# Attention scores with the decay bias folded into a 67-row product, and value products in two groups

## The diff under test

The running sums of a head become three rounded parts of 576 values, which go to a table in memory. For each pair a second copy of k's high part is made by DMA into a tile of its own (kcum, 67 rows: 64 of k high, 3 of the running sums); q low has 64 rows and three rows of ones below them, so that the product with q low carries the bias. The separate bias product and its selector go; the mask becomes one product for both heads of a unit, in the rounded 32-bit type instead of bf16. The queries come from memory in the order in which the products want them, so that GpSimd has three operations per pair instead of five. The value products of tiles 0 and 1 are issued after unit 3, those of tiles 2 and 3 after unit 6.

```diff
-VALUES_AFTER = {1: (0,), 2: (1,), 4: (2, 3), 6: (4, 5)}
+VALUES_AFTER = {3: (0, 1), 6: (2, 3, 4, 5)}
-CUM_STEPS = 12
+CUM_STEPS = 8
...
+            def load_kcum(p, par):
+                e.wait_ge(prep_step, PREP * p + 1)
+                e.dma_start(kcum[par][0:D, :, :].bitcast(f32), kst[par][0:D, :, :].bitcast(f32))\
+                    .then_inc(kcum_loaded[par], 16)
+                e.dma_start(kcum[par][D:KR, :, :].bitcast(f32),
+                            cum_dram[bass.ds(2 * p, 2), :, :].rearrange("h c s -> c h s"))\
+                    .then_inc(kcum_loaded[par], 16)
...
             for c in range(2, FT):
                 load_w0(c)
+                if c == 3:
+                    e.wait_ge(cum_step, CUM_STEPS)
+                    e.dma_start(cum_dram, cparts[:, :, :].bitcast(f32)).then_inc(cum_stored, 16)
             load_k(1, 1)
+            e.wait_ge(cum_stored, 16)
+            load_kcum(0, 0)
...
+                load_kcum(p + 1, 1 - par)
...
-                e.tensor_tensor(main(q), rm, ones(512), ALU.mult).then_inc(prep_step, 1)
-                e.tensor_tensor(tail(q), rt, ones(TAIL), ALU.mult).then_inc(prep_step, 1)
-                e.wait_ge(prep_step, count + 3)
-                e.tensor_tensor(main(l), rm, main(q).bitcast(f32), ALU.subtract).then_inc(prep_step, 1)
-                e.tensor_tensor(tail(l), rt, tail(q).bitcast(f32), ALU.subtract).then_inc(prep_step, 1)
+                e.tensor_tensor(q[:, :], qraw[:, :], ones(QW), ALU.mult).then_inc(prep_step, 1)
+                e.wait_ge(prep_step, count + 2)
+                e.tensor_tensor(l[0:D, :], qraw[0:D, :], q[0:D, :].bitcast(f32), ALU.subtract)\
+                    .then_inc(prep_step, 1)
-            step(e.memset(sel[:, :], 0.0))
-            for part in range(3):
-                ins = (e.affine_select(out=sel[:, :]...
...
-                        e.matmul(o, q[:, cols], k[:, c, 0:w], start=True, stop=False)
-                        e.matmul(o, l[:, cols], k[:, c, 0:w], start=False, stop=False)
-
-                        e.matmul(ps[:, SBANK[u], col + w - P:col + w], identb[:, :], maskd[:, :],
-                                 start=False, stop=False)
-                        mm = e.matmul(o, sel[:, bass.ds(p * 256 + 128 * c, P)], cum3[:, VOFF[t]:VOFF[t] + w],
-                                      start=False, stop=True)
+                        e.matmul(o, q[:, cols], k[:, c, 0:w], start=(n == 0), stop=False)
+                        e.matmul(o, l[0:KR, cols], kc[0:KR, c, 0:w], start=False, stop=False)
+                    diagonal = ps[:, SBANK[u], 0:heads * w].rearrange("p (c n) -> p c n", c=heads)[:, :, w - P:w]
+                    mm = e.matmul(diagonal, identr[:, :], maskd[:, :, :].broadcast_to([P, heads, P]),
+                                  start=False, stop=True)
...
-                for j in range(last + 1):
-                    for c in range(2):
-                        x = first[c] + P * j
-                        mm = e.matmul(ps[64 * c:64 * c + 64, OB, P * last:P * last + P], v[:, c, j, :],
-                                      pT[:, x:x + P], start=(j == 0), stop=(j == last))
+                for t in sorted({t for t, _ in first}):
+                    for j in range(t + 1):
+                        for c in range(2):
+                            x = first[t, c] + P * j
+                            mm = e.matmul(ps[64 * c:64 * c + 64, OB, P * t:P * t + P], v[:, c, j, :],
+                                          pT[:, x:x + P], start=(j == 0), stop=(j == t))
...
-            def cum_tiles():
-                for t in range(QT + 1):
-                    w = min(P * (t + 1), S)
-                    ins = e.tensor_scalar(rel[:, VOFF[t]:VOFF[t] + w], cum[:, 0:w], cum[:, w - 1:w], None,
-                                          ALU.subtract)
-                link(ins)
-
             def cum_part(part):
-                if part == 0:
-                    e.wait_ge(pool_step, 6)
-                link(e.tensor_copy(cb[:, :], rel[:, :]))
-                link(e.tensor_copy(cum3[32 * part:32 * part + 32, :], cb[:, :]))
-                if part < 2:
-                    link(e.tensor_tensor(rel[:, :], rel[:, :], cb[:, :], ALU.subtract))
+                link(e.tensor_copy(cparts[:, part, :], cum[:, :]))
+                if part < CR - 1:
+                    link(e.tensor_tensor(cum[:, :], cum[:, :], cparts[:, part, :].bitcast(f32), ALU.subtract))
...
                 if c == 2:
-                    cum_tiles()
-                if 3 <= c < 6:
-                    cum_part(c - 3)
-                if c == 2:
+                    for part in range(CR):
+                        cum_part(part)
+                if c == 4:
                     k_lo(0, 0)
```

More of the change, by code:

```diff
@@ L22 @@
 HALF = S // 2
-VOFF = [0, 128, 384, 768, 1280]
-VALL = VOFF[-1] + S
-QW = 2 * 512 + 4 * TAIL
+QMAIN = [0, 512 + 3 * TAIL]
+QTAIL = [512, 512 + TAIL]
+QW = 2 * S + TAIL
+CR = 3
+KR = D + CR
 CHUNK = 1024
@@ L59 @@
 PTW = RT + P
-PREP = 5
+PREP = 3
 EARLY = 5
-CUM_STEPS = 12
+CUM_STEPS = 8
 TB = 4
@@ L69, with attention_mlp @@
 RB = 7
-def attention_mlp(nc, qT, kT, v_main, v_tail, s_in, w3T, w_out1, w12, w_in, w_out2, g, w3o_dram, out):
+def attention_mlp(nc, qT, kT, v_main, v_tail, s_in, w3T, w_out1, w12, w_in, w_out2, g, w3o_dram, cum_dram, out):
     f32, f32r, bf16 = mybir.dt.float32, mybir.dt.float32r, mybir.dt.bfloat16
@@ L90, in attention_mlp @@
         ident = sb(ctx, "ident", [P, P])
-        identb = sb(ctx, "identb", [P, P], bf16)
+        identr = sb(ctx, "identr", [P, P], f32r)
         g_sb = sb(ctx, "g_sb", [P, FT, 1])
@@ L116, in attention_mlp @@
         with ExitStack() as ph:
-            kst, qhi, qlo = [], [], []
+            kst, kcum, qhi, qlo = [], [], [], []
             for i in range(2):
                 kst.append(sb(ph, f"kst{i}", [P, 2, S], f32r))
+                kcum.append(sb(ph, f"kcum{i}", [P, 2, S], f32r))
                 qhi.append(sb(ph, f"qhi{i}", [P, QW], f32r))
                 qlo.append(sb(ph, f"qlo{i}", [P, QW], f32r))
-            qraw = sb(ph, "qraw", [P, 2, S])
+            qraw = sb(ph, "qraw", [P, QW])
             kraw = [sb(ph, f"kraw{i}", [P, 2, S]) for i in range(2)]
@@ L129, in attention_mlp @@
                 cum = sb(pr, "cum", [32, S])
-                cb = sb(pr, "cb", [32, VALL], bf16)
             prob = sb(ph, "prob", [P, POFF[-1] + S + TAIL])
[L132 to L135, removed]
+            mraw = sb(ph, "mraw", [P, 3, TAIL])
+            maskd = sb(ph, "maskd", [P, 1, P], f32r)
+            maskt = sb(ph, "maskt", [P, TAIL], f32r)
             nmax = sb(ph, "nmax", [P, NSTAT])
@@ L142, in attention_mlp @@
             with ExitStack() as pr:
-                rel = sb(pr, "rel", [32, VALL])
+                cparts = sb(pr, "cparts", [32, CR, S], f32r)
             pT = sb(ph, "pT", [P, PTW])
@@ L184, in attention_mlp @@
         v_loaded = sems("v_loaded", 2)
+        cum_stored, kcum_loaded = sem("cum_stored"), sems("kcum_loaded", 2)
         prep_step = sem("prep_step")
@@ L239, in load_q @@
                 for dup in range(2):
-                    e.dma_start(qraw[64 * dup:64 * dup + 64, :, :], qT[p]).then_inc(q_loaded, 16)
+                    e.dma_start(qraw[64 * dup:64 * dup + 64, :], qT[p]).then_inc(q_loaded, 16)
             def load_k(p, par):
@@ L274, in _ @@
                 load_w0(c)
+                if c == 3:
+                    e.wait_ge(cum_step, CUM_STEPS)
+                    e.dma_start(cum_dram, cparts[:, :, :].bitcast(f32)).then_inc(cum_stored, 16)
             load_k(1, 1)
-            e.wait_ge(pool_step, 12)
+            e.wait_ge(cum_stored, 16)
+            load_kcum(0, 0)
+            e.wait_ge(pool_step, 9)
             load_v(0, 0)
@@ L330, in _ @@
             step(e.memset(ident[:, :], 0.0))
[L331 to L334, removed]
+            step(e.memset(mraw[:, :, :], 0.0))
             step(e.memset(one[:, :, :], 1.0))
@@ L341, in _ @@
             for par in range(2):
-                step(e.memset(qhi[par][:, 1024 + TAIL:1024 + 2 * TAIL].bitcast(f32), 0.0))
-                step(e.memset(qlo[par][:, 1024 + TAIL:1024 + 2 * TAIL].bitcast(f32), 0.0))
+                step(e.memset(qlo[par][:, 0:QTAIL[1]].bitcast(f32), 1.0))
+                step(e.memset(qlo[par][:, QTAIL[1]:QTAIL[1] + TAIL].bitcast(f32), 0.0))
+                step(e.memset(qlo[par][:, QTAIL[1] + TAIL:QW].bitcast(f32), 1.0))
             settle()
@@ L346, in _ @@
                                  base=0, pattern=[[-1, P]], channel_multiplier=1))
-            step(e.affine_select(out=identb[:, :], in_=identb[:, :], compare_op=ALU.not_equal, fill=1.0,
-                                 base=0, pattern=[[-1, P]], channel_multiplier=1))
-            step(e.affine_select(out=maskd[:, :], in_=maskd[:, :], compare_op=ALU.is_ge, fill=MASKED,
+            mdiag = mraw[:, 0:2, :].rearrange("p c n -> p (c n)")
+            step(e.affine_select(out=mdiag, in_=mdiag, compare_op=ALU.is_ge, fill=MASKED,
```

(88 more changed lines are left out.)

## The computation

```python
def _attn_ref(q, k, v, s):
    scores = D ** -0.5 * np.matmul(q, k.transpose(0, 1, 3, 2))
    cum = np.cumsum(np.maximum(s, 0.0), axis=-1)
    bias = -(cum[:, :, :, None] - cum[:, :, None, :])
    scores = np.where(causal, -1e9, scores + np.minimum(bias, 0.0))
    attn = np.exp(scores - np.max(scores, axis=-1, keepdims=True))
    attn = attn / (np.sum(attn, axis=-1, keepdims=True) + 1e-9)
    return np.matmul(attn, v)

x = attention output as (2304, 512)
x = ((x @ w1) * (x @ w2)) @ w3 @ w_out       # moe: d_ff 1024
h = x @ w_in                                 # moe2
out = layernorm(h * softmax(h)) * g_ln @ w_out2
```

## The kernel as it stood

| | |
|---|---|
| median of 3 runs | 806.59 us (804.94 to 809.1) |
| profiled execution | 810.8 us, its span 809.0 us |
| TensorE busy | 778.7 us, 96% |
| VectorE, ScalarE, GpSimd busy | 421.3, 271.1, 230.2 us |
| granted clock in 0:40, 40:60 and 60:75 us | 0.85, 0.79, 1.00 |
| the last five weight chunks of the prologue (L470 x120) | from 42.24 us, 30.34 us long |
| w_lo of chunk 2, then of chunk 3, start on VectorE | 18.08 and 36.82 us |
| one pair: the first 384-column product with q high starts at | 180.53 us, and again at 193.67 us |
| value groups of 4, 8, 12 and 16 records, start to the next start | 0.37, 0.58, 0.81 and 1.03 us |
| busy in 150:200 us: PE, DVE, ACT, POOL | 50.00, 35.58, 28.45, 41.08 us |

### Profiler output for the unedited kernel

One profiled execution on the slowest core, in us unless ns is written; L12 is line 12 of the kernel. 1 busy time (PEld: TensorE's weight loads), 2 busy tenths in 40 slices (PEclk: granted clock), 3 DMA queues, 4 the chain that ended last, 5 costly groups with the idle time before them and its releaser, 6 DMA issues.

```text
span 809.0 us, 13289 instructions
## 1 busy us (share of the span) xinstructions
PE 778.7 (96%) x5078; PEld 685.5 (85%) x5094; DVE 421.3 (52%) x660; ACT 271.1 (34%) x604; POOL 230.2 (28%) x163
## 2 busy tenths in 40 slices
PE   7399989999999999999999999999899999999998
PEld 6278767787778799999999999999778888888886
DVE  4975677777776624122121211302786566566553
ACT  3014635555556532122131221312322232323222
POOL 5904887886646008100000000000760000000000
PEclk9689999999999999999999999999999999999999
DMA  7148545553443204100000000000100000000001
GB/s 218 40 155 248 148 129 147 151 143 102 117 102 88 68 1 156 53 1 1 0 0 0 0 0 0 0 1 1 46 7 14 26 18 21 26 26 13 26 26 40
DMA packets 23640, 47.61 MB, mean 59 GB/s; under 512 B 4640, under 2 KB 12832, under 8 KB 23488
## 3 DMA queue, kind: packets, MB, share of 16 engines
q1 hardware_dynamic: 23472, 45.18, 19.3%
q10 hardware_dynamic: 144, 2.10, 0.7%
HBM read 40.45 MB, written 6.82 MB: 58 GB/s over the span
## 4 chain that ended last, share of the span: by engine, by line
PE 90%; DVE 6%; DMA 2%; issue 1%; ACT 1%; SPq 0%; another core or an unknown queue 0%; ACTq 0%; DVEq 0%
PE ps L616 25%; PE ps L730 12%; PE ps L705 12%; PE ps L676 11%; PE ps L541 6%; PE ps L573 5%; PE ps L470 4%; PE ps L505 3%; PE ps L506 2%; PE ps L714 2%; PE ps L510 2%; DVE wb_lo L1094 1%; DVE rel L959 1%; PE ps L586 1%; PE ps L508 1%
## 5 line engine op out<-in xcount | busy, mean ns | idle before, releaser
L616 PE MATMUL ps<-x_hi,wa_hi 128*128 128x384 f32 x384 | 128.8, 335 | 0.2 <-issue 0.2
L616 PE MATMUL ps<-x_hi,wa_lo 128*128 128x384 f32 x384 | 128.3, 334 | 0.0
L616 PE MATMUL ps<-x_lo,wa_hi 128*128 128x384 f32 x384 | 128.3, 334 | 0.0
L1042 DVE TENSOR_TENSOR ab<-a_sb,ps 128x384 f32<-128x384 f32 x48 | 26.6, 554 | 187.8 <-ACT a_sb L818 187.8
L791 ACT ACTIVATE prob<-ps,nmax 128x128 f32<-128x128 f32 (+2 forms) x144 | 79.5, 557 | 90.8 <-DVE nmax L1008 90.8
L410 POOL TENSOR_TENSOR wb_hi<-raw,one 128x1024 fp32r<-128x1024 f32 x4 | 9.3, 2326 | 242.5 <-PE ps L616 242.2
L1008 DVE TENSOR_REDUCE nmax<-ps 128x1 f32<-128x384 f32 (+4 forms) x112 | 69.2, 618 | 16.7 <-PE ps L510 9.3
L616 PEld LDWEIGHTS ps<-x_hi,wa_hi 128*128 128x128 f32 x384 | 72.1, 188 | 0.5 <-issue 0.4
L616 PEld LDWEIGHTS ps<-x_lo,wa_hi 128*128 128x128 f32 x384 | 72.1, 188 | 0.0
L616 PEld LDWEIGHTS ps<-x_hi,wa_lo 128*128 128x128 f32 x384 | 72.1, 188 | 0.0
L818 ACT ACTIVATE a_sb<-ps 128x384 f32<-128x384 f32 x48 | 23.6, 492 | 129.3 <-PE ps L616 129.3
(11 more groups left out here) (136 smaller groups left out, 1710.9 us busy)
## 6 DMA issues: line engine op xcount, KB each, us to landing
qraw<-qT SPq DMA_DIRECT2D x32, 288.0 KB, 4.2
kraw<-kT SPq DMA_DIRECT2D x32, 288.0 KB, 4.4
out<-osb SPq DMA_DIRECT2D x18, 256.0 KB, 2.0
vv<-v_main SPq DMA_DIRECT2D x16, 256.0 KB, 4.1
raw<-w SPq DMA_DIRECT2D x8, 512.0 KB, 4.6
w_raw<-w3T SPq DMA_DIRECT2D x7, 512.0 KB, 3.4
w_raw<-w_out SPq DMA_DIRECT2D x8, 256.0 KB, 4.4
w3o<-w3o_sb ACTq DMA_DIRECT2D x1, 2048.0 KB, 9.0
```

The source lines that it names most:

```text
L616: mm = e.matmul(o, x[:, f, ws], y[:, k, :], start=(k == 0 and t == 0), stop=(k == KT - 1 and t == 2))
L1042: e.tensor_tensor(ab[:, f % 2, :], a_sb[:, f % 2, :], ps[:, 2 * (f % 2) + 1, 0:NT], ALU.mult)\
```

## Forecast, written ahead of the run

VectorE was taken to hold TensorE up in the prologue, and TensorE's gapless stream to bound the 16 pairs. Savings of 14 and 24 us gave 806.6 - 14 - 24 = 768.6 us; predicted 769 us, range 756 to 785.

## On the chip

Run time went up by 1.6%.

The change made the kernel slower: its time is 1.0165 times that of the kernel before, with an interval of 1.0083 to 1.0246. The profiled execution took 817.69 us against 810.8 us. Two of the four executions behind this ratio, at 843 us (all four: median 833.49 us), and one of the five behind a second comparison, at 841.45 us, are left out of the ratios, since TensorE's granted clock was lower in them. The second comparison gave 821.19 us against 808.75 us, a ratio of 1.0159.

What follows compares the result with a forecast made beforehand.

Steps and rivals of the forecast that it cites:

- The prologue would save 14 us, 10 to 18: Prologue: with less VectorE work, chunk 3 ready near 27 us instead of 42.24, saving 14 us (10 to 18).
- GpSimd's selector slowed VectorE: Prologue: VectorE's 11.18 us of relative sums and 5.27 us split called slow beside GpSimd's selector work, which goes.
- TensorE's stream alone would shorten by 1.6 to 1.8 us a pair: The 16 pairs: bias products, masks, type changes and value groups together save TensorE alone 1.6 to 1.8 us a pair.
- the bias products: In each pair: all ten bias products go, saving about 1.3 us (3,136 columns, at 0.17 us per 384).
- the masks: In each pair: nine bf16 masks at 0.06 us become seven 32-bit ones at 0.12 us, costing 0.3 us.
- Some of the gain would return as waits: In each pair: with the stream shorter, VectorE's chain nearly reaches unit 5's transposes, so some gain returns as waits.
- 1.5 us a pair would be left, 24 us over 16 pairs: The 16 pairs: net saving after returned waits taken as 1.5 us a pair, 24 us in all.
- the 0.90 us before the addition: In each pair: VectorE waits 0.9 us for the last unit's exponential before copying unit 3's transposes, beside 9.3 us work.
- Two value groups would be a gain: In each pair: two value groups fewer (0.15 us fixed each) and fewer type changes give another 0.6 us.
- The copy of k by DMA would land in time: In each pair: the extra DMA copy of k starts over 10 us before its scores and should land in time.
- The strongest way to the other side: Rival: k's copy lands late, TensorE waits 2.5 us in each of 16 pairs, about 809 us; slower given 0.03.

## Review

### Why the prediction was wrong

**The main cause.** The kernel became slower because VectorE's addition to the 128x9 row sums waited in 12 of the 16 pairs for a GpSimd operation: it lasted 2.02 to 2.08 us, where it takes 0.17 us undisturbed and took 0.52 us at the median before, with TensorE idle behind it. With that addition left out (the reciprocal in its place, nothing else altered) the changed kernel took 790.43 us instead of 821.19; with the addition kept and GpSimd's work started only behind it, 787.13 us. Either way a regular pair at the full clock takes 12.80 us instead of 14.65, and the difference of 1.85 us is the hold-up, 2.02 - 0.17 us. (The two chips took 809.41 and 808.75 us for the kernel before.) Over 12 pairs that is 22.2 us. Six of these pairs ran at a granted clock near 0.89 and took 15.7 to 15.9 us, together 7.3 us more than at 14.65. The sum, 29.5 us, is what attention gained when the addition went (232.5 to 203.5 us, 29.0). So the loss is three quarters hold-up and one quarter the lower clock in every second pair behind stalls of up to 1.84 us; in the two-group kernel without the addition, whose longest regular stall is 0.58 us, the granted clock was 1.00 in 150:250 us.

Neither half of the change does this alone. With the value products in two groups and nothing else, the old kernel took 810.05 us, as before; with the rest of the change and four groups it took 780 or 798 us, faster than before. Only together do they put the addition into GpSimd's second operation in every regular pair.

**How a shorter stream sets this off.** GpSimd starts preparing a pair when TensorE finishes the scores of unit 6: an operation of 2.1 us, then one of 2.2. VectorE's addition comes after the maximum and the exponential of the same scores. Before, it started 1.62 us after GpSimd (191.30 - 189.68), inside the first operation, and waited 0.35 us (0.52 - 0.17) for its end. The faster stream reaches unit 6 while VectorE is still at k's low part and a copy, so the maximum starts 0.95 us after the last product of unit 6 (182.51 - 181.56) where it had started 0.4 us after it (189.65 - 189.22 in the kernel before). The addition then starts 2.23 us after GpSimd (184.16 - 181.93), 0.17 us into the second operation, and waits for all of it. The hold-up lasts to the end of the GpSimd operation that is under way, so 0.61 us more of lag cost 1.55 us. With four value groups the addition started 0.04 us ahead of GpSimd's first operation in seven traced pairs and took 0.17 us.

The traces show the hold-up as a matter of the kind of operation: in one place the addition varied from 172 to 2,077 ns and the reciprocal from 215 to 218 ns. The Trainium skill, "SBUF — State Buffer", section "Who interferes with whom", says that GpSimd and VectorE share a pair of memory ports as an exclusive lock, that tensor_scalar can take it in its 2-port modes, and that whoever issues first holds it for the whole instruction. The ends agree with that here: 186.23 against 186.20 us. That it is the ports is the page's account; the runs show the hold-up, and not its place nor the mode of this addition.

**Point by point.**

- *The prologue would save 14 us, 10 to 18.* Right: the first row maximum came 16.6 us earlier. That GpSimd's selector slowed VectorE was also right, and larger than said. With the selector only moved behind the five relative sums, these fell from 11.18 to 4.17 us, but the operations behind them then took the hold-up, and the kernel gained 0.55%. Less work mattered too: of the 16.6 us the move alone brought 5.1.
- *TensorE's stream alone would shorten by 1.6 to 1.8 us a pair.* Right. In the fastest kernel (four groups, no addition, wait moved), where TensorE is never idle in a regular pair, the products of the scores take 4.92 us instead of 6.24, and two value groups save another 0.30 us (12 and 28 records take 0.81 and 1.68 us undisturbed, the four groups 2.79): 1.62 us. Of the terms, the bias products had taken 1.12 us, not the 1.3 us that was put down (and 3,136 columns at the rate it named are 1.39), and the masks rose by 0.15 us (0.60 to 0.75), not by 0.3.
- *Some of the gain would return as waits, 1.5 us a pair would be left, 24 us over 16 pairs.* This is the step that failed, in size and in kind. The prediction counted the 0.90 us before the addition, which stayed 0.90, and took the addition's own 0.52 us as work. It was already mostly a wait for GpSimd, 0.17 us when undisturbed, and became 2.02 us. A regular pair rose by 2.06 us instead of falling by 1.5. Without the addition it fell by 0.34 us with two value groups and by 0.6 to 0.9 us with four; with the wait moved too, by up to 1.3 us. So even without the hold-up the 24 us were not there: attention took 203.5 us without the addition, 6 us less than before, and 190.2 us in the fastest kernel, 19 us less. A second limit was left out of the sum: with four groups and no addition GpSimd's five operations follow one another without a gap in 12.5 us, and the pair lasts 12.5 us for as long as GpSimd splits weights. In the kernel with the wait moved it is again 12.51 us until then, and 11.82 us after.
- *Two value groups would be a gain.* Wrong here. In the old kernel alone they made no difference (ratio 1.0008, 0.9992 to 1.0024). In the folded kernel without the addition they took 790.4 us against 778.9 with four and 781.0 with three, because tile 2's products no longer fill the time in which VectorE, which stands 0.90 us for the last exponential, catches up with copies and row maxima. With the copy of unit 3's transposes and the next maximum ahead of that wait, two groups took 779.6 us and four 775.6.
- *The copy of k by DMA would land in time.* Right: in the changed kernel's list of waits TensorE never stands for it. The strongest way to the other side that was named, this copy, was not the one that came.

What stays open: whether the executions at 798 us of the four-group kernel, none of which was traced, are those in which the addition came second. That all five executions without the addition lay within 2.4 us speaks for it, their lower clock (0.983 and 0.987 against 0.998 and 1.0) allows another reading: in a traced execution of the changed kernel, pairs with the same additions took 17.1 us at a granted clock of 0.80, where 14.65 us was the time at 1.00. Why the clock falls in every second pair of the changed kernel is open as well.

### What to carry to other kernels

Read the duration of a small VectorE operation against the same operation elsewhere: if it varies and its end falls together with the end of a GpSimd operation, it is a wait, and its price depends on the phase of two engines and can jump by a whole GpSimd operation when a third engine becomes faster. Take it out of the way before shortening the stream: drop it, replace it by a kind that is not held up, or start GpSimd's work behind it. Look also whether GpSimd's operations follow one another without a gap: then they set the pace, and a faster TensorE gains nothing. And before products that look like fixed overhead are merged, see which copy or exponential they give time to.

### What the runs showed of the hardware

- A tensor_scalar on 128x9 numbers took 172 to 2,077 ns beside GpSimd, a reciprocal in its place 215 to 218 ns.
- The hold-up goes both ways: with four groups and no addition, GpSimd's split of 1,024 columns took 3.00 us beside VectorE's operation for k's low part, against 1.89 us, and that operation 1.66 us, against 1.35.
- Product with 67 rows: at 256 columns it takes 0.12 us from start to start, like the one with 128 rows (184.38 - 184.26 and 184.50 - 184.38).
- A 32-bit mask product over both heads (256 columns with gaps, the weights an identity) costs somewhat more than another product of 256 columns: the next unit's transposes follow 0.17 us behind it, against 0.12 us, in an undisturbed pair (190.81 to 190.98 in the four-group kernel without the addition).
- Pairs with the same work took 14.65 us at a granted clock of 1.00, 15.9 us at 0.89 and 17.1 us at 0.80.
- In the prologue a copy of 32x1856 bf16 took 0.63 us alone and 4.15 us beside GpSimd's selects.
